# A token-routing stage rearranged: tile list on GpSimd, gates finished later, unit products split up, one signal per gathered half

### Which function is being tuned?

```python
def reference(**kwargs):
    # r, k, v, w: (4, 8, 768, 48); u: (8, 48)
    attn_out = _attn_ref(...)        # a decaying state over 768 steps, per batch and head
    x = attn_out.transpose(0, 2, 1, 3).reshape(3072, 384)
    x = _moe_ref(x, ...)
    return _moe2_ref(x, ...)         # (h * clip(h + 3, 0, 6) / 6) @ w_out, h = x @ w_in, 2048 wide

def _moe_ref(x, w_skip, w_gate, w1, w2):      # 8 experts, 384 -> 1024 -> 384
    do_compute = x @ w_skip > 0
    xc = x[do_compute]
    logits = xc @ w_gate
    e_idx = np.argmax(logits, axis=1)
    probs = np.exp(logits - logits.max(-1, keepdims=True))
    probs /= probs.sum(-1, keepdims=True) + 1e-09
    gate_w = probs[np.arange(len(xc)), e_idx]
    y[mask_e] = gate_w[mask_e, None] * (np.maximum(xc[mask_e] @ w1[e], 0.0) @ w2[e])   # per expert e
    out = x.copy()
    out[do_compute] = xc + y
    return out
```

### What was edited?

The sum behind `etab` and the value `ntiles` move to GpSimd: VectorE still compares, into a tile laid out the other way round, and GpSimd adds its seven rows in three steps and writes both results. The two last steps of the gates (add 1e-9, reciprocal) go behind the four one-hot operations on VectorE, and GATE's transpose behind TAB0 on TensorE. The 24 unit products in one piece become 8 ahead of COUNT, 8 behind RANK, 8 behind GATE, 4 behind TAB and 5 behind the first transposes of gathered rows, 33 in all. The two halves of the gathered rows have a semaphore each, TensorE waits for each half apart, and transposes half by half.

```diff
@@ -184,7 +184,7 @@
...
         til_oh = rt.take(UNITS, COLS)
-        ecmp = rt.take(TILES + 2, E - 1)
+        ecmp = rt.take(E - 1, TILES + 2)
         esum = rt.take(TILES + 2)
@@ -291,7 +293,7 @@
...
         cols_done = sem("cols_done")
-        xg_in = sem("xg_in")
+        xg_in = [sem(f"xg_in{i}") for i in range(SB)]
         keep_done = sem("keep_done")
@@ -402,8 +404,9 @@
...
             sp.sem_inc(sp_turns, 1)
-            sp.wait_ge(xg_in, tiles * (16 * SB) + 2 * 16 * SB)
-            sp.sem_inc(sp_turns, 1)
+            for i in range(SB):
+                sp.wait_ge(xg_in[i], tiles * 16 + 2 * 16)
+                sp.sem_inc(sp_turns, 1)
             sp.wait_ge(gate_in, tiles * (16 * SB) + 2 * 16 * SB)
@@ -491,6 +494,17 @@
...
+            pool.wait_ge(ecmp_done, 1)
+            nc.gpsimd.tensor_scalar(ntiles[:], tend[0:1, E - 1:E], 1.0 / SL, 1.0, ALU.mult, ALU.max).then_inc(past_done, 1)
+            nc.gpsimd.tensor_tensor(ecmp[0:1, 0:3, :], ecmp[0:1, 0:3, :], ecmp[0:1, 3:6, :], ALU.add).then_inc(past_done, 1)
+            pool.wait_ge(past_done, 2)
+            nc.gpsimd.tensor_tensor(ecmp[0:1, 0:2, :], ecmp[0:1, 0:2, :], ecmp[0:1, 2:7:4, :], ALU.add).then_inc(past_done, 1)
+            pool.wait_ge(past_done, 3)
+            nc.gpsimd.tensor_tensor(esum[0:1], ecmp[0:1, 0, :], ecmp[0:1, 1, :], ALU.add).then_inc(past_done, 1)
+            pool.wait_ge(past_done, 4)
+            nc.gpsimd.tensor_copy(etab[:], esum[0:1]).then_inc(plan, 1)
+
+
             tiles = tiles_used(pool)
@@ -500,7 +514,7 @@
...
                     pool.indirect_dma_start(out=xg[:, i, 0:DM], out_offset=None, in_=xa[:, :],
-                                            in_offset=bass.IndirectOffsetOnAxis(ap=at[i], axis=0)).then_inc(xg_in, 16)
+                                            in_offset=bass.IndirectOffsetOnAxis(ap=at[i], axis=0)).then_inc(xg_in[i], 16)
@@ -677,20 +691,14 @@
...
             link(nc.vector.reduce_sum(gate, ex, X))
-            link(nc.vector.tensor_scalar(gate, gate, 1e-9, None, ALU.add))
-
             dve.wait_ge(count_done, 1)
...
             link(nc.vector.tensor_tensor(tbase, tend, room, ALU.subtract))
-            link(nc.vector.tensor_tensor(ecmp, down(step_sl[:, 0:TILES + 2], TILES + 2, E - 1),
-                                         along(tend[:, 0:E - 1], TILES + 2, E - 1), ALU.is_ge))
-            link(nc.vector.reduce_sum(esum, ecmp, X))
-            link(nc.vector.tensor_copy(etab[:], esum[0:1, :]))
-            link(nc.vector.tensor_scalar(ntiles[:], tend[0:1, E - 1:E], 1.0 / SL, 1.0, ALU.mult, ALU.max), plan)
-            link(nc.vector.reciprocal(gate, gate), gate_done)
+            link(nc.vector.tensor_tensor(ecmp, along(step_sl[:, 0:TILES + 2], E - 1, TILES + 2),
+                                         down(tend[:, 0:E - 1], E - 1, TILES + 2), ALU.is_ge), ecmp_done)
@@ -705,6 +713,8 @@
...
                                         ALU.is_equal).then_inc(pos_done, 1)
+            link(nc.vector.tensor_scalar(gate, gate, 1e-9, None, ALU.add))
+            link(nc.vector.reciprocal(gate, gate), gate_done)
             dve.wait_ge(tab0_done, 1)
@@ -866,7 +876,8 @@
...
             x_part(0)
-            act.wait_ge(xg_in, 16 * SB)
+            for i in range(SB):
+                act.wait_ge(xg_in[i], 16)
             act.wait_ge(gate_in, 16 * SB)
@@ -879,7 +890,8 @@
...
                 free(act, yg_done, t * SB + (SB - 1), SB)
-                act.wait_ge(xg_in, t * (16 * SB) + 2 * 16 * SB)
+                for i in range(SB):
+                    act.wait_ge(xg_in[i], t * 16 + 2 * 16)
                 act.wait_ge(gate_in, t * (16 * SB) + 2 * 16 * SB)
@@ -1022,15 +1034,16 @@
...
+            def fill(n):
+                for i in range(n):
+                    pe.matmul(psum[:, 2, 0:P], ident[:], ident[:], start=True, stop=True)
+
+            fill(8)
             pe.wait_ge(oneh_done, 1)
...
             pe.matmul(RANK, before[:], oneh.rearrange("p e i -> p (e i)"), start=False, stop=True).then_inc(rank_done, 1)
-            pe.wait_ge(gate_done, 1)
-            pe.transpose(GATE, gate, ident[:]).then_inc(gateT_done, 1)
-
-            for i in range(24):
-                pe.matmul(psum[:, 5, 0:P], ident[:], ident[:], start=True, stop=True)
+            fill(8)
@@ -1041,16 +1054,21 @@
...
             table(TAB0, val_first).then_inc(tab0_done, 1)
+            pe.wait_ge(gate_done, 1)
+            pe.transpose(GATE, gate, ident[:]).then_inc(gateT_done, 1)
+            fill(8)
             pe.wait_ge(vals_done, 1)
             table(TAB, vals).then_inc(tab_done, 1)
+            fill(4)
...
             def transpose_g(t):
-                pe.wait_ge(xg_in, t * (16 * SB) + 16 * SB)
-                for k in range(KD):
-                    for i in range(SB):
+                for i in range(SB):
+                    pe.wait_ge(xg_in[i], t * 16 + 16)
+                    pe.sem_inc(pe_turns, 1)
+                    for k in range(KD):
                         at = (k % 2) * SL + i * P
@@ -1061,6 +1079,7 @@
...
             transpose_g(0)
+            fill(5)
             pe.wait_ge(gate_sb_done, 1)
...
             with pe.Fori(0, tiles) as t:
```

More of the change, by code:

```diff
@@ L285, in build @@
         plan = sem("plan")
+        ecmp_done = sem("ecmp_done")
+        past_done = sem("past_done")
         tables = sem("tables")
```

### What did one profiled run look like?

How to read it: one execution, slowest core, us unless ns; L and a number is a source line. 1 busy time by engine, 2 the same in 40 slices (tenths; PEclk the granted TensorE clock), 3 DMA queues, 4 the chain that set the end, 5 groups by cost and what they waited for, 6 DMA issues and landing times.

```text
span 751.7 us, 13784 instructions
## 1 busy us (share of the span) xinstructions
PE 697.5 (93%) x4981; PEld 602.0 (80%) x4981; DVE 416.1 (55%) x593; ACT 287.4 (38%) x523; POOL 143.5 (19%) x185
## 2 busy tenths in 40 slices
PE   1899898977999999956999999999999999999997
PEld 1777777867999999955888888888888888888885
DVE  5899999975567666654654433433343343334332
ACT  0234243412555555533554333433243333334332
POOL 8344444203344444440000000000000000000000
PEclk9999999986899999987999999999999999999999
DMA  8788887126466555633430200200020010001001
GB/s 336 261 287 305 304 293 278 65 85 248 136 226 240 222 211 205 216 100 127 112 120 1 84 0 0 84 0 0 0 84 0 0 53 31 0 0 43 0 1 42
DMA packets 27789, 90.10 MB, mean 120 GB/s; under 512 B 4306, under 2 KB 13582, under 8 KB 22516
## 3 DMA queue, kind: packets, MB, share of 16 engines
q1 hardware_dynamic: 17232, 74.03, 27.7%
q10 hardware_dynamic: 7524, 9.47, 3.6%
q0 software_dynamic: 3008, 6.28, 2.5%
HBM read 73.26 MB, written 17.32 MB: 120 GB/s over the span
## 4 chain that ended last, share of the span: by engine, by line
PE 80%; DVE 9%; issue 4%; DMA 2%; POOL 2%; ACT 1%; ACTq 1%; POOLq 0%; DVEq 0%; SPq 0%
PE psum L1059 23%; PE psum L1061 23%; PE psum L1060 23%; PE psum L1001 3%; DVE attention L570 2%; DVE attention L589 2%; DVE attention L606 1%; PE psum L1096 1%; DVE attention L597 1%; DMA attention<-wg_in_dram 1%; PE psum L1039 1%; PE psum L950 1%; PE psum L960 1%; PE psum L1033 1%; PE psum L1055 1%
## 5 line engine op out<-in xcount | busy, mean ns | idle before, releaser
L775 DVE SCALAR_TENSOR_TENSOR last<-last,psum 128x512 f32<-128x512 f32 x96 | 66.0, 688 | 156.3 <-ACT last L903 156.3
L903 ACT ACTIVATE last<-psum,three 128x512 f32<-128x512 f32 x96 | 66.2, 689 | 153.9 <-PE psum L1061 153.9
L1059 PE MATMUL psum<-xT_hi,wm_hi 128*128 128x512 f32 x288 | 112.4, 390 | 1.6 <-DVE xT_lo L760 1.6
L1059 PE MATMUL psum<-g_hi,wm_hi 128*128 128x512 f32 x288 | 112.5, 391 | 0.0
L1061 PE MATMUL psum<-g_hi,wm_lo 128*128 128x512 f32 x288 | 112.2, 389 | 0.0
L1060 PE MATMUL psum<-xT_lo,wm_hi 128*128 128x512 f32 x288 | 112.1, 389 | 0.0
L1061 PE MATMUL psum<-xT_hi,wm_lo 128*128 128x512 f32 x288 | 112.1, 389 | 0.0
L1060 PE MATMUL psum<-g_lo,wm_hi 128*128 128x512 f32 x288 | 112.0, 389 | 0.0
L779 DVE TENSOR_TENSOR g_lo<-last,g_hi 128x512 fp32r<-128x512 f32 x96 | 66.5, 693 | 67.3 <-ACT g_hi L906 67.3
L906 ACT CAST g_hi<-last 128x512 fp32r<-128x512 f32 x96 | 59.7, 622 | 74.7 <-DVE last L775 74.7
L1059 PEld LDWEIGHTS psum<-xT_hi,wm_hi 128*128 128x128 f32 x288 | 54.0, 188 | 14.0 <-issue 2.9
(11 more groups left out here) (135 smaller groups left out, 1123.8 us busy)
## 6 DMA issues: line engine op xcount, KB each, us to landing
experts<-w_in_dram SPq DMA_DIRECT2D x17, 1536.0 KB, 6.6
attention<-wrkv_dram SPq DMA_DIRECT2D x24, 1024.0 KB, 5.0
attention<-wrkv_dram SPq DMA_DIRECT2D x24, 260.0 KB, 2.8
last<-wm_in_dram SPq DMA_DIRECT2D x16, 384.0 KB, 3.3
xa_dram<-attention ACTq DMA_DIRECT2D x24, 192.0 KB, 2.3
xb_dram<-attention ACTq DMA_DIRECT2D x24, 192.0 KB, 2.4
last<-xb_dram SPq DMA_DIRECT2D x6, 768.0 KB, 5.4
out_dram<-last SPq DMA_DIRECT2D x6, 768.0 KB, 3.8
```

What stands on the lines that cost most here:

```text
L775: nc.vector.scalar_tensor_tensor(out=g6[i], in0=rel[i], scalar=6.0, in1=FP[i], op0=ALU.min, op1=ALU.mult).then_inc(g6_done, 1)
L903: nc.scalar.activation(rel[i], FP[i], ACT.Relu, bias=three[:, 0:1]).then_inc(rel_done, 1)
L1059: pe.matmul(dst, a_hi, b_hi, start=first, stop=False)
```

### What were the times without the change?

| | |
|---|---|
| median of 3 runs | 754.79 us (754.45 to 755.16) |
| the profiled execution, its own time / its span | 753.47 us / 751.7 us |
| PE / PEld busy in the span | 697.5 us (93%) / 602.0 us (80%) |
| DVE / ACT / POOL busy in the span | 416.1 us (55%) / 287.4 us (38%) / 143.5 us (19%) |
| chain that ended last: PE / DVE | 80% / 9% of the span |

### What was predicted before the run?

The prediction took one chain through routing (VectorE steps, TensorE's tables, first gathered tile) as the bound. Between 8 us gained (5 path, 3 clock) and 1.5 us it took 5: 749.9 us, range 746.3 to 753.6.

### What happened to the run time?

Change in run time: -0.44%.

| | before | changed |
|---|---|---|
| median of 20 runs each | 754.76 us (753.15 to 756.38) | 751.24 us (747.89 to 755.15) |
| the profiled execution, its own time / its span | 753.47 / 751.7 us | 753.17 / 751.4 us |

The ratio of the times is 0.9956, with a 95% interval of 0.9945 to 0.9966: the change takes 3.3 us (2.6 to 4.2) off 754.76. The two profiled executions differ by only 0.3 us. The profiled one of before was quicker than its median, the changed one slower than its own. So the totals of the two traces do not show the gain, and the stages have to be read one by one.

A forecast was written before the change was run, and what follows sets the result against it.

The forecast's parts named there:

- VectorE's chain: Routing on VectorE ahead of the slots: about 1.3 us leaves, so the one-hot rows end at 170.3 us.
- TAB0 was to follow the one-hot rows: TensorE's first routing table: ends near 171.0 us at full clock, 4 us earlier, or near 172.8 at half.
- high case: Routing to first tile, everything at full clock: 5 us from the shorter chain plus 3 from the clock, 8 us gained.
- the path: Chain through routing to the first tile: gives 5 us at full clock; at half, products eat that and 1 us more.
- low case: Tables at half clock: the chain gives nothing and loses 1 us, the clock returns 2.5, so 1.5 us gained.
- the clock returning: First tile on TensorE: products closer to it bring full clock back sooner, worth 3 us, or 2.5 with half-clock tables.
- the middle: Whole kernel: 5 us gained, taken between sums of 8 us at full clock and 1.5 us with half-clock tables.
- The gates' later store: Store of the gates in routing, issued later by the change: may cost a little, no size given.
- The strongest way to the slower side: Tables and 17 products at half clock, first tile 1 us later, clock still low: 755.8 us; chance of slower 0.06.

### Why the change made it faster, and what of the forecast held

The forecast was 749.9 us, 5 us off. Measured were 3.3 us off (751.24 against 754.76 us), from the ratio of the times. The main cause is how many unit products TensorE has around the tables and where they stand. With the rest of the change and 24 products in one piece the kernel was 0.8 us faster (0 to 1.5); with the products in their new places as well it was 3.3 us faster (2.6 to 4.2), and with the new products alone 1.6 us (0.3 to 2.9).

In the trace the gain is the clock in the first expert tile. TensorE's granted clock is back at 2.4 GHz before the tile starts (185.2 us of the span), where it came back 6 us into it (192.3 us). From its first product to the second tile's transposes the tile takes 8.7 instead of 11.4 us. The chain ahead of it is no shorter (28.9 against 28.8 us from attention's last products). With the products in their new places and nothing else changed, the tile took 8.7 us and started 1.3 us later. With the rest of the change and the 24 products in one piece, the tile started 2.0 us earlier but took 11.1 us. The reordering makes room in the chain, and the products use it up to buy the clock.

Which of the products earn it is not settled. Without the 17 behind TAB0 the tile started 2.1 us earlier than in the changed kernel, took 1.9 us longer at half clock, and the kernel was still 2.3 us faster than before (1.5 to 3.2). So the late products trade path for clock at about par, and their own 1.0 us lies within the noise.

The granted clock of every timed execution, as a mean over the span, bears this out, with no choice of a trace in it:

| kernel | executions | mean granted clock, median (lowest to highest) |
|---|---|---|
| before | 38 | 0.971 (0.971 to 0.975) |
| the rest of the change, 24 products in one piece | 12 | 0.971 (0.969 to 0.973) |
| changed, without the 17 late products | 10 | 0.973 (0.969 to 0.975) |
| before, with the 33 products alone | 12 | 0.977 (0.973 to 0.982) |
| changed | 26 | 0.978 (0.974 to 0.982) |
| changed, 20 products behind RANK | 6 | 0.983 (0.980 to 0.984) |

Step by step the forecast came out like this:

- VectorE's chain was to be 1.3 us shorter. It is 1.2 us shorter. GpSimd writes the tile list by 165.4 us, where VectorE had written it by 165.0. The first expert's weights reach ScalarE 1.4 us later (174.6 against 173.2 us), but the chain to the first tile does not go through them. That step held.
- TAB0 was to follow the one-hot rows instead of 24 products, and to end at 171.0 us at full clock or 172.8 at half. It ended at 172.65, at half.
- The forecast had a high case (5 us from the path, 3 from the clock) and a low one. The low case had the path losing 1 us, through the tables and products at half clock, and the clock returning 2.5 us. The trace shows this case: the path lost 0.2 us and the clock returned 2.7, 2.5 us together. The term that was mis-sized is the path. The forecast took the middle between a gain of 5 us and a loss of 1, though the trace of before spoke for the low case: the clock had fallen at 161.6 us in 3.5 us of idle time, and at 175.2 as soon as TAB0's products had ended. After the change 2.9 us of idle time are left ahead of TAB0, and the clock fell 0.4 us into TAB0. That 5 us came within 2 us of the measured time owes something to luck: it is the middle of two cases, and no mechanism in the forecast gives it.
- That the idle time ahead of TAB0 brought it to half clock is supported by one pair of traces. In both the clock was at half for 3.4 us while the products behind RANK ran or TensorE waited behind them, and back by 166.3 us. With 8 products behind RANK and 1.5 us of idle time it fell again 2.3 us into TAB0; with 20 products and no idle time TAB0 ran at full clock in 2.8 us. With the 20 products the first tile started 3.7 us earlier than in the changed kernel, and the kernel took 749.5 us, 5.0 us under the kernel before by the ratio; from the changed kernel's 3.3 us the intervals do not part it. The high case needed a fast TAB0, and the change does not give it. The clock still fell once more there, late in TAB, for 3.4 us.
- The gates' later store cost nothing on the chain to the first tile: the gathered gates were there at 186.5 us, where they had been there at 188.7. With the path shortened by the 20 products it does cost: the store took 5.4 us beside the weights, and the second tile's transposes waited 0.5 us for rows.
- The strongest way to the slower side, the clock staying low in the first tile as well, was not seen in any of five traces with the late products.

The profiled pair shows 0.3 us and the medians 3.5. Much of the difference lies where the change does nothing. In the last stage the clock came back 2.8 us behind the first transposes in the profiled execution before and 7.8 us in the one after, and from the stage's first product to the end it was 404.2 against 405.8 us. Over all traces this stretch was 404.2 to 404.3 us when the clock came back about 3 us behind the transposes, and 405.8 to 406.4 us otherwise, in kernels whose last stage is the same but for the 50 products of one. The pair is also a lopsided draw: the execution before had a mean clock of 0.973, above its kernel's median, and the one after 0.975, below its own. Among 20 executions of the changed kernel the six at 0.977 or less took 753.2 us in the median and the nine at 0.980 or more 750.4 us.

The Trainium skill, "TensorE: Matmul & The Clock Gate", section "What's actually happening", says that the activity window behind the clock is "free-running" and does not restart with the kernel, so that the same kernel has different numbers of slow products from run to run. The executions agree: the changed kernel, with nothing altered, had mean clocks from 0.974 to 0.982.

What stays open: up to the second tile the two traces differ by 2.5 us and the medians of the whole by 3.5. A third trace of the same routing code (the one with 50 products ahead of the last stage) had the clock up when TAB0 began, TAB0 took 3.95 us, and the stretch was 3.4 us shorter than before. So executions differ here too, and the clocks above say that the two traces of the changed kernel, both at 0.975, are of its slower kind; where the faster ones save their time no trace shows. The semaphores for each half of the gathered rows and the order of the transposes were not tried by themselves. In the traces TensorE waited for gathered rows neither before nor after.

### What carries over to other kernels?

Products that only keep TensorE's clock up are worth what the stage behind them saves, less what they delay, and at half clock they take nearly twice as long: eight took 3.6 us here instead of 1.95. Look first for the idle gap ahead of which the clock is up and behind which it is down (2.9 us ahead of TAB0), and try products in that gap up to the moment the operands come; here that made the tile start 3.7 us earlier in the trace and took a further 1.7 us off, which is not clear of noise. Products set behind the fall are paid at the slow rate. And where two traces differ by less than the medians do, compare them stage by stage, with the granted clock beside each stage.

### What did the runs show of the hardware?

- The same instructions can meet a different clock from execution to execution. Up to RANK and the eight products behind it, the changed kernel and the one with 50 products ahead of the last stage are the same. In two traces of the first the clock stayed at 2.4 GHz there, in the trace of the second it was at 1.2 GHz from 162.7 to 166.1 us, and the eight products took 3.28 instead of 1.95 us.
- TensorE can be busy without a break and stay at 1.2 GHz for long: in the changed kernel it was busy in every two-microsecond stretch from 168 to 184 us at 0.50 to 0.53, through both tables, 12 unit products and GATE, and the clock came back only at 185.2.
- The clock can also fall behind a long busy stretch. With 50 products ahead of the last stage (11.3 us at 2.4 GHz) and a wait of 2.3 us behind them, it fell at 340.2 us, 0.9 us into the transposes, and stayed at half for 6.8 us.
- The clock can fall in or right behind the tables, with TensorE busy up to then. Before the change it fell at 175.2 us, right behind TAB0; with 20 products behind RANK it fell at 176.6 us, while TAB ran.
- A small store can be slow beside large loads. With 20 products behind RANK the gates' 12 KB took 5.4 us to land while the DMA engines moved about 400 GB/s, the experts' weights for the most part. In the kernel before, a store of 192 KB at the end of attention, with no such load beside it, landed in 2.0 us.
